# First attention steps with five steps' inputs loaded at once, low parts of the first weights made by accumulating transfers, second weights split in place

### Which function is being tuned?

```
for t in range(S):                       # attention
    state = alpha[:, :, t, :, None] * state + einsum('bhd,bhe->bhde', k[:, :, t], v[:, :, t])
    y[:, :, t] = einsum('bhd,bhde->bhe', q[:, :, t], state)

h = x @ w_in                             # first layer, rational activation
P = a[0] + a[1] * h + a[2] * h**2 + a[3] * h**3
Q = 1.0 + abs(b[0]) * abs(h) + abs(b[1]) * h**2
x = (P / (Q + 1e-06)) @ w_out

h = x @ w_in2                            # second layer, mish
sp = where(h > 20.0, h, log1p(exp(minimum(h, 20.0))))
out = (h * tanh(sp)) @ w_out2
```

### What was edited?

- Each step's alpha, k and q now come as 112 whole partitions in one transfer each (the host fills the 16 unused rows with ones), and steps 0 to 4 have input buffers of their own: step 0 and steps from 5 on in LD, steps 1 to 4 in T, with their values in V and T. Steps 0 to 3 also write their output into places of their own (GH and GL for steps 1 to 3).
- The reciprocal of the decay is built in QK instead of RS, and the order of VectorE, ScalarE and TensorE in steps 0 to 4 is rewritten.
- The first layer's raw weights land directly in the place of WH. ScalarE rounds them in place, writes the negative of the high part to WL, and GpSimd issues a second transfer of the same raw weights that adds to WL in memory. The first 9 chunks are split before the block loop, the other 7 during blocks 0 to 11.
- The second layer's raw weights land directly in the place of WL, one chunk as soon as the block that last reads it is summed. They are split between blocks 88 and 108.
- Blocks 80 to 95 get a loop of their own by pairs, with five PSUM banks for h instead of two.
- The second layer's output product has the features on the partitions (9 matmuls of 512 columns a block instead of 12 of 384), and the host transposes the result.

The core of the diff:

```diff
+EARLY = 5
+FREE = BLOCKS - FB
+FIRST = 9
+SPLITS1 = {0: (9, 10), 4: (11, 12), 8: (13, 14, 15)}
+SPLITS2 = {88: (0,), 90: (1,), 92: (2,), 94: (3, 4), 96: (5, 6), 98: (7,), 100: (8, 9), 102: (10,), 104: (11, 12),
+           106: (13, 14), 108: (15,)}
...
+        RAW = nc.alloc_sbuf_tensor_at("RAW", [P, FB, WCH], F32, offset=w_at)
+        LOW = nc.alloc_sbuf_tensor_at("LOW", [P, FB, WCH], F32, offset=w_at + 4 * FB * WCH)
...
+        def arrived(c):
+
+            if 0 < c < EARLY:
+                return T[:, (c - 1) * 3 * TILE:c * 3 * TILE].rearrange("p (a n) -> p a n", a=3)
+            return LD[:, :, :]
...
         def h_bank(n):
-            return bank[3 + n % 2] if n < BLOCKS else bank[4 + n % 4]
+            if n < FREE:
+                return bank[3 + n % 2]
+            return bank[3 + (n - FREE) % 5] if n < BLOCKS else bank[4 + n % 4]
...
-            for f in range(FB):
-                e.wait_ge(S["w_high"], f + 1)
-                e.tensor_tensor(WL[:, f, :], raw1(f), WH[:, f, :].bitcast(F32),
-                                ALU.subtract).then_inc(S["w_low1"], 1)
+            def add_raw(f):
+                e.wait_ge(S["w_neg"], f + 1)
+                e.dma_start(WL[:, f, :], w[0, f], accum_op=ALU.add).then_inc(s_wl[f], 16)
+
+            for f in range(FIRST):
+                add_raw(f)
...
-                for i, p in HALVES:
-                    e.dma_start(LD[p:p + DH, 0, :], akq[c, i, :, 0:TILE]).then_inc(S["alpha"], 16)
+                e.dma_start(arrived(c)[0:ROWS, 0, :], akq[c, :, 0:TILE]).then_inc(s_a[c % EARLY], 16)
...
+            def load_w(m, f):
+                if m:
+                    e.wait_ge(S["summed"], BLOCKS - FB + f + 1)
+                e.dma_start((LOW if m else RAW)[:, f, :], w[m, f]).then_inc(s_w[f], 16)
...
             def x_high(c):
                 i = c // SPT
                 e.wait_ge(S["y_made"], c + 1)
-                if c:
+                if c >= SPT:
                     e.wait_ge(S["x_laid"], 96 * c)
...
             def split_w(m, f):
...
+                e.wait_ge(s_w[f], 16 * (m + 1))
+                e.activation(WH[:, f, :], (LOW if m else RAW)[:, f, :], ACT.Copy).then_inc(S["w_high"], 1)
+                if not m:
+                    e.wait_ge(S["w_high"], f + 1)
+                    e.activation(WL[:, f, :], WH[:, f, :].bitcast(F32), ACT.Copy, scale=-1.0).then_inc(S["w_neg"], 1)
...
             def rational(n):
...
-                else:
-                    e.wait_ge(S["w_low1"], FB)
...
+            for f in range(4):
+                e.dma_start(RAW[:, f, :], w[0, f]).then_inc(s_w[f], 16)
             e.preload_act_table_set("natural_log_exp_and_others")
...
             scan(0)
             scan(1)
+            decayed_k(0)
+            newton_a(0)
+            newton_b(0)
+            decayed_q(0)
             for c in range(SPT + 1):
-                newton_a(c)
-                decayed_k(c)
-                newton_b(c)
...
-                decayed_q(c)
-                decayed_state(c)
-                scan(c + 2)
-                if c:
-                    x_low(c - 1)
-                mask(c, 1)
-                mask(c, 0)
+                scan(c + 2)
+                mask(c, 1)
+                mask(c, 0)
+                if c < SPT:
+                    decayed_k(c + 1)
+                    newton_a(c + 1)
+                    newton_b(c + 1)
+                    if c == SPT - 1:
+                        x_low(c)
+                    decayed_state(c + 1)
+                    decayed_q(c + 1)
+                    if c < SPT - 1:
+                        x_low(c)
...
+            for n in range(FREE, BLOCKS, 2):
+                correction(n - 2)
+                quotient(n - 2)
+                corrected(n - 2)
+                for f in SPLITS2.get(n - 2, ()):
+                    w_low(f)
+                numerator(n)
+                numerator(n + 1)
+                g_low(n - 2)
```

More of the change, by code:

```diff
@@ L108, in work, with values, values_arrived, outputs @@
             return [T[:, (first + 2 * i) * TILE:(first + 2 * i + width) * TILE] for i in range(WORK)]
[L110 to L120, removed]
+        def arrived(c):
+            if 0 < c < EARLY:
+                return T[:, (c - 1) * 3 * TILE:c * 3 * TILE].rearrange("p (a n) -> p a n", a=3)
+            return LD[:, :, :]
+        def values(c):
+            if VB <= c < EARLY:
+                first = 3 * (EARLY - 1) * TILE + (c - VB) * D_MODEL
+                return T[:, first:first + D_MODEL]
+            return V[:, c % VB, :]
+        def values_arrived(c):
+            return s_v[c % EARLY], 16 * (c // EARLY + 1)
         X2R = QK[:, :, :, :].rearrange("p b a n -> p (b a n)")
         def h_bank(n):
-            return bank[3 + n % 2] if n < BLOCKS else bank[4 + n % 4]
+            if n < FREE:
+                return bank[3 + n % 2]
+            return bank[3 + (n - FREE) % 5] if n < BLOCKS else bank[4 + n % 4]
         Y4 = Y.rearrange("p (a n) -> p a n", a=PAIRS)
+        def outputs(c):
+            if 0 < c < SPT:
+                return (GH, GH, GL)[c - 1][:, (0, 2, 0)[c - 1]:(2, 4, 2)[c - 1], :].rearrange(
+                    "p a (j s n) -> p (a j) s n", j=2, s=2)
+            return XA[:, :, :, :]
         def x_place(c):
             b, t = (c // SPT) % 2, slice((c % SPT) * STEP, (c % SPT + 1) * STEP)
+            xa = outputs(c)
             for i, p in HALVES:
-                yield X[i * DH:(i + 1) * DH, b, :, :, t], XA[p:p + DH, 0:KT, :, :]
-                yield X[2 * DH:P, b, i, :, t], XA[p:p + 32, KT, :, :]
-                yield X[2 * DH + 16 * i:2 * DH + 16 * (i + 1), b, 2, :, t], XA[p + 32:p + DH, KT, :, :]
+                yield X[i * DH:(i + 1) * DH, b, :, :, t], xa[p:p + DH, 0:KT, :, :]
+                yield X[2 * DH:P, b, i, :, t], xa[p:p + 32, KT, :, :]
+                yield X[2 * DH + 16 * i:2 * DH + 16 * (i + 1), b, 2, :, t], xa[p + 32:p + DH, KT, :, :]
         def g_parts(n):
@@ L159, in pool_program @@
                 e.wait_ge(S["h_k"], n + 1)
-                if n % 4 == 0 and SPT + n // SPT + 1 < STEPS:
+                if n >= FREE:
+                    e.wait_ge(S["g_made"], n // 2)
+                elif n % 4 == 0 and n < FREE - SPT:
                     e.wait_ge(S["decayed_q"], SPT + n // SPT + 2)
@@ L163, in pool_program @@
                     e.wait_ge(S["z_made"], n // 2)
-                elif n % 4 == 1 and SPT + n // SPT < STEPS:
+                elif n % 4 == 1:
                     e.wait_ge(S["x_low"], SPT + n // SPT + 1)
-                elif n % 4 == 1:
-                    e.wait_ge(S["g_made"], n // 2)
                 elif n % 4 == 2:
                     e.wait_ge(S["z_made"], n // 2)
-                elif n % 4 == 3:
+                else:
                     e.wait_ge(S["g_made"], n // 2)
                 e.tensor_tensor(t2, t2, t1, ALU.mult).then_inc(S["q_made"], 1)
+                for f in SPLITS1.get(n - 3, ()):
+                    add_raw(f)
@@ L182, in load_kq @@
             def load_kq(c):
-                e.wait_ge(S["one_ld"], 1)
-                if c >= 1:
+                if c == EARLY:
+                    e.wait_ge(S["decayed_kt"], 1)
+                    e.wait_ge(S["decayed_q"], 1)
+                elif c > EARLY:
                     e.wait_ge(S["decayed_kt"], c)
                     e.wait_ge(S["decayed_q"], c)
-                for i, p in HALVES:
-                    e.dma_start(LD[p:p + DH, 1:3, :].rearrange("p a n -> p (a n)"),
-                                akq[c, i, :, TILE:3 * TILE]).then_inc(S["kq"], 16)
+                e.dma_start(arrived(c)[0:ROWS, 1:3, :].rearrange("p a n -> p (a n)"),
+                            akq[c, :, TILE:3 * TILE]).then_inc(s_kq[c % EARLY], 16)
@@ L191, in load_v @@
             def load_v(c):
[L192 to L196, removed]
+                if c >= EARLY:
+                    before = c - VB if c >= EARLY + VB else c % VB
+                    e.wait_ge(S["y_made"], before + 1)
+                    e.wait_ge(S["state_made"], left(before))
@@ L198, in lay_x @@
+                e.dma_start(values(c), v[c]).then_inc(s_v[c % EARLY], 16)
             def lay_x(c):
@@ L201, in lay_x @@
                     e.dma_start(to.bitcast(F32), of.bitcast(F32)).then_inc(S["x_laid"], 16)
[L203 to L206, removed]
+            def load_w(m, f):
+                if m:
+                    e.wait_ge(S["summed"], BLOCKS - FB + f + 1)
+                e.dma_start((LOW if m else RAW)[:, f, :], w[m, f]).then_inc(s_w[f], 16)
             load_alpha(0)
+            load_kq(0)
             load_alpha(1)
-            load_kq(0)
             load_v(0)
-            load_w1(0)
+            load_kq(1)
             load_alpha(2)
-            load_w1(1)
-            load_w1(2)
-            e.dma_start(CF[:, :], coef.to_broadcast([P, 6])).then_inc(S["coef"], 16)
[L217 to L220, removed]
-                if c:
[L222 to L225, removed]
-                if c:
```

(156 more changed lines are left out.)

119 lines of the change are left out of this document (48 added, 71 removed).

### What does the profiler show before the change?

One profiled execution on the slowest core, in us unless ns is written; L12 is line 12 of the kernel. 1 busy time (PEld: TensorE's weight loads), 2 busy tenths in 40 slices (PEclk: granted clock), 3 DMA queues, 4 the chain that ended last, 5 costly groups with the idle time before them and its releaser, 6 DMA issues.

```text
span 989.9 us, 14700 instructions
## 1 busy us (share of the span) xinstructions
PE 930.9 (94%) x5392; PEld 789.9 (80%) x5392; DVE 897.6 (91%) x1027; ACT 655.4 (66%) x820; POOL 161.0 (16%) x124
## 2 busy tenths in 40 slices
PE   5588999999999999999997879999999999999997
PEld 5566788778788778878775669999999999999996
DVE  5889999999999999998888798999999999999995
ACT  3448878888787887787878774565555555655552
POOL 4552232222222222223222200000000000000000
PEclk8769999999999999999999999999999999999999
DMA  6662222222322322210222221010010010000000
GB/s 188 195 161 56 57 65 49 56 65 59 95 49 49 104 49 69 76 41 17 81 96 79 80 74 55 1 63 2 1 64 1 1 65 1 31 2 1 33 1 32
DMA packets 40055, 56.01 MB, mean 57 GB/s; under 512 B 5168, under 2 KB 29744, under 8 KB 39984
## 3 DMA queue, kind: packets, MB, share of 16 engines
q1 hardware_dynamic: 39984, 55.07, 20.4%
HBM read 36.18 MB, written 9.44 MB: 46 GB/s over the span
## 4 chain that ended last, share of the span: by engine, by line
PE 75%; DVE 7%; ACT 6%; issue 5%; DMA 3%; POOL 2%; SPq 1%; DVEq 0%; ACTq 0%; POOLq 0%
PE PS L356 12%; PE PS L357 11%; PE PS L358 11%; PE PS L383 7%; PE PS L385 7%; PE PS L384 6%; PE PS L375 5%; PE PS L377 5%; PE PS L376 5%; PE PS L334 2%; PE PS L320 2%; DVE T L728 1%; PE PS L292 1%; DMA LD<-akq 1%; DVE T L718 1%
## 5 line engine op out<-in xcount | busy, mean ns | idle before, releaser
L356 PE MATMUL PS<-X,WH 128*128 128x512 f32 x576 | 232.9, 404 | 14.6 <-DVE T L689 11.7
L358 PE MATMUL PS<-X,WL 128*128 128x512 f32 x576 | 228.3, 396 | 0.0
L357 PE MATMUL PS<-X,WH 128*128 128x512 f32 x576 | 227.9, 396 | 0.0
L508 ACT ACTIVATE GH<-T 128x1024 fp32r<-128x1024 f32 x96 | 101.6, 1058 | 126.6 <-DVE T L728 126.4
L172 POOL TENSOR_TENSOR T<-T 128x512 f32<-128x512 f32 x96 | 125.1, 1304 | 364.4 <-DVE T L718 156.5
L356 PEld LDWEIGHTS PS<-X,WH 128*128 128x128 f32 x576 | 109.5, 190 | 41.9 <-issue 21.3
L383 PE MATMUL PS<-WH,GH 128*128 128x384 f32 x384 | 130.3, 339 | 7.3 <-issue 5.8
L385 PE MATMUL PS<-WH,GL 128*128 128x384 f32 x384 | 130.2, 339 | 0.0
L384 PE MATMUL PS<-WL,GH 128*128 128x384 f32 x384 | 129.7, 338 | 0.0
L358 PEld LDWEIGHTS PS<-X,WL 128*128 128x128 f32 x576 | 109.1, 189 | 23.8
L357 PEld LDWEIGHTS PS<-X,WH 128*128 128x128 f32 x576 | 109.6, 190 | 19.0
(11 more groups left out here) (65 smaller groups left out, 1430.0 us busy)
## 6 DMA issues: line engine op xcount, KB each, us to landing
LD<-akq SPq DMA_DIRECT2D x48, 192.0 KB, 3.5
X<-XA SPq DMA_DIRECT2D x48, 144.0 KB, 2.7
T<-w SPq DMA_DIRECT2D x16, 384.0 KB, 6.6
LD<-w SPq DMA_DIRECT2D x16, 384.0 KB, 3.0
LD<-akq SPq DMA_DIRECT2D x48, 96.0 KB, 2.2
V<-v SPq DMA_DIRECT2D x24, 192.0 KB, 3.4
x<-XO SPq DMA_DIRECT2D x6, 768.0 KB, 3.8
QK<-x SPq DMA_DIRECT2D x6, 768.0 KB, 5.0
```

The lines of the kernel that those rows point to most:

```text
L356: e.matmul(h, WH[:, f, wk], XH[:, b, k, :], start=k == 0, stop=False)
L357: e.matmul(h, WH[:, f, wk], XL[:, b, k, :], start=False, stop=False)
L358: last = e.matmul(h, WL[:, f, wk], XH[:, b, k, :], start=False, stop=k == KT - 1)
```

### How long did it take before?

| quantity | before |
|---|---|
| median of 3 runs | 987.88 us (987.13 to 990.36) |
| the profiled execution's own time | 991.62 us |
| its span in the profile | 989.9 us |
| TensorE matmul busy (PE) | 930.9 us, 94% |
| VectorE busy (DVE) | 897.6 us, 91% |
| ScalarE busy (ACT) | 655.4 us, 66% |
| GpSimd busy (POOL) | 161.0 us, 16% |
| moved by DMA | 56.01 MB, mean 57 GB/s |

### What happened to the run time?

The kernel now needs 1.6% less time.

| | before | after |
|---|---|---|
| median | 987.9 us (987.1 to 990.4) | 972.7 us (971.3 to 974.7) |
| ratio, 95% interval | | 0.9843 (0.9819 to 0.9868) |
| the profiled execution's own time, span | 991.62 us, 989.9 us | 971.28 us, 969.5 us |
| DMA bytes | 56.01 MB | 64.62 MB |
| read from HBM | 36.18 MB | 44.83 MB |

The change made the kernel 15.2 us faster, less than half of the 34 us forecast, and 0.7 us above the upper end of the range. Gains read from their traces therefore add up to some 5 us too much, and a stage's gain may be too high by up to that.

The account below looks back on a forecast made before the run. TensorE was taken to set the pace over nearly the whole span, with gains mainly where it idles. Start 18 us, passage 14 us and second layer 2 us sum to 34 us, from 987.9 to 954 us, between 936 and 972 us.

Parts of the forecast that it names:

- The start: First 72 us: without the wait for all sixteen low parts, block 0 begins near 50 to 54 us; 18 us gained.
- The step that failed: At the start: more than 10 MB must land by block 0, taking as long as the steps at 188 to 195 GB/s.
- The other term: At the start: a chain of four steps, 8 us each from VectorE operations, after a start near 14 us.
- The way to the other side: Blocks 0 to 15 wait about 4 us each for low parts, 64 us against 34 gained: 1018 us; chance of slower 0.06.
- The passage: Between the layers: five banks for h and raw weights not passing through LD return most of TensorE's idle time; 14 us.
- The second layer: Output product: twelve matmuls of 384 columns take 2.10 us, nine of 512 take 2.08; 2 us over 96 blocks at most.

### Why was the prediction right in its sign and wrong in its size?

**The main cause of the shortfall.** The start of the kernel is bounded by transfers, and the change adds to them. Making the low parts by a second, accumulating transfer takes the subtractions off GpSimd, but it reads each weight chunk twice: 3.54 MB more in the first 66 us, on DMA engines whose queues' shares then summed to 102%. With the nine early accumulating transfers left out, so that nine low parts stay unfinished, the kernel took 957.7 us instead of 972.7 us, and block 0 began at 50.7 us instead of 65.5 us; these 15 us are most of the 18.7 us by which the forecast was too low. Times of kernels measured in different sets, as these two, compare to some 2 us. The Trainium skill says on its page "DMA: Bandwidth & Descriptors", under "Issuing engines are not separate DMA queues", that transfers issued by different engines run on the same 16 DMA engines and interleave. The traces agree: the alpha of step 6, which SyncE issues, landed at 57.6 us with GpSimd's nine transfers and at 42.8 us without them.

**The start: 18 us forecast, 5.5 us at block 0, 1.5 us by block 80.** The step that failed is the sentence that more than 10 MB must land by about 50 us and that this takes as long as the four steps. It put nothing on the second pass and took the rate of before. With the second pass left out, block 0 began at 50.7 us, within the 50 to 54 us forecast, and by then 13.0 MB had moved at 255 GB/s: more bytes at a higher rate than assumed, so that even there the time came out partly by luck. With it, 17.57 MB moved in the first 66 us at 266 GB/s: the rate was better than assumed, the amount worse. The other term, four steps of 8 us each, was too large: VectorE ran them in 5.9 us each, and step 3 was through at 37 us. Had only the compute bounded the start, block 0 would have come near 42 us, an estimate from these 37 us and the forecast's 5 us for laying the last x.

**The way to the other side.** The forecast named accumulating transfers so slow, or crowding out the step inputs so much, that blocks 0 to 15 wait for their low parts, and priced this at 4 us for each of sixteen blocks, 64 us, as an unlikely case. Half of it came about: the step inputs were crowded out. The other half did not: TensorE waited for no transfer of a low part between 60 and 240 us. The price is 15 us, once, before block 0, and it cancels most of the gain at the start instead of turning the sign.

**Order or volume.** With all work kept and only the queue rearranged (the last x and the next alpha ahead of two weight chunks, a scan behind a mask) the kernel took 968.1 us. So this order is worth some 5 us (4.6 by the times) and the volume 15: TensorE then stood 13.7 us waiting for the laying of x, where it had waited 19.6 us behind VectorE's scan.

**What was given back.** The gain at block 0 was not kept whole: blocks 0 to 12 took 59.5 us before and 62.8 us after. The windows from 72 to 130 us show ScalarE as the engine that filled up, first before, then after (us; busy of PE, PEld, DVE, ACT, POOL; clock; DMA share; GB/s):

```profile
72.00:130.00 58.00, 51.50 (x338) 39.93 (x338) 54.66 (x76) 46.80 (x63) 15.45 (x12) 0.97 0.27 62
```

```profile
72.00:130.00 58.00, 48.59 (x317) 37.93 (x317) 53.09 (x73) 53.93 (x73) 18.88 (x17) 0.97 0.45 89
```

ScalarE goes from 46.8 to 53.9 us of 58, by the copies and the negations of the seven chunks that are split inside the loop. That these cause the loss is argued from these rows; no run moved them. The loss shows also without the early accumulating transfers (63.3 us for the same blocks), so it does not hang on when block 0 begins. A further 2 us went between blocks 12 and 60 and 1.4 us came back by block 76; no run shows why.

**The passage: 14 us forecast, about 10.6 us measured.** About 1.4 us of them belong to the new output product, whose first 20 blocks lie in the stretch: with the old product put back the kernel took 164.9 us from block 80 to block 116, against 163.5 us. The size was nearly right; the reason that the forecast gave was not the one. It credited five banks and weights that land in place. With two banks put back the kernel took 975.6 us, with the weights through the small buffer again 973.9 us: 2.9 and 1.2 us of 10.6, the second no more than sets of runs differ by. What is left is the loop of its own for blocks 80 to 95 with the splits placed anew, or an overlap in which either of the two suffices. The traces point to the splits, though no run undid them alone: 6.7 of the 10.6 us came in blocks 88 to 95, where VectorE made eight of the sixteen low parts before, 0.95 us each, and makes three now. The small buffer did cost time with the old splits: ScalarE waited 4.6 us for raw weights between 480 and 565 us before, and 0.8 us when the buffer alone was put back. The cause stays open.

**The second layer: at most 2 us forecast, 8 us measured.** The term was mis-sized. The forecast compared twelve matmuls of 384 columns (2.10 us) with nine of 512 at the spacing that the trace of before showed (0.231 us). It took that spacing for a constant. With the new product all 512-column matmuls start 0.227 us apart, those into h too, and a block takes 4.08 us instead of 4.19. With the old product put back the kernel took 980.9 us, 8.2 us more, and the spacing was 0.231 us again. That this term came out 6 us better than forecast hides as much of the shortfall at the start.

### What carries over to other kernels?

When work moves from an engine to a transfer, add its bytes to the stretch in which it runs, at the rate and share of that stretch: a stretch that looks compute-bound because it is badly ordered may be transfer-bound once the order is mended. In a queue that issues in order, put what the next step waits for ahead of bulk loads; but order moves only a part of a saturated stretch, and volume has to go as well. A start-to-start distance read from one mix of instructions need not hold in another, so a term that multiplies it by a hundred blocks deserves a range of its own.

### What did the runs show of the hardware that was not expected?

- The packets of transfers that add in memory took 1.5 times the engine time of plain copies of the same bytes from the same queue: 18.3 against 12.0 us for 3.54 MB. The other queues' packets took longer beside the copies, so that the rate of all queues differed by 2% only (266 and 271 GB/s).
- Issuing can become slow while the DMA engines are full. Six small transfers that lay x took SyncE 9.64 us between 39.6 and 49.2 us, one of them 4.9 us, where the six of a step took 3.9 to 5.1 us before. It is not slow throughout: the issue behind them took 0.58 us at a DMA share of 1.11, and no run shows what makes the difference. The timeline of SyncE in the changed kernel:

```profile
39.60 9.64 SPq L229 DMA_DIRECT2D X<-GH  x6
49.29 0.58 SPq L207 DMA_DIRECT2D LD<-akq  x1
```

- VectorE's operations on two SBUF inputs were about three times as long while GpSimd subtracted weights. The groups of VectorE before, from 12 to 72 us (line, operation, shapes, count, busy us, mean ns, idle before):

```profile
L623 DVE TENSOR_TENSOR QK<-LD,DEC 112x512 f32<-112x512 f32 x5 | 10.6, 2129 | 2.5 <-DMA LD<-akq 2.5
L636 DVE SCALAR_TENSOR_TENSOR RS<-QK,RS 112x512 f32<-112x512 f32 x6 | 10.5, 1756 | 0.0
```

and after, from 12 to 38 us, where GpSimd only issues transfers:

```profile
L665 DVE SCALAR_TENSOR_TENSOR QK<-RS,QK 112x512 f32<-112x512 f32 x5 | 3.5, 692 | 0.2
...
L652 DVE TENSOR_TENSOR QK<-T,DEC 112x512 f32<-112x512 f32 x4 | 2.7, 680 | 0.0
```

  The product of k and the decay fell from 2.13 to 0.68 us, the second Newton step from 1.76 to 0.69 us. The trace of before shows the same Newton step both ways, at 24.23 us while GpSimd stood idle and at 32.98 us beside its subtractions:

```profile
24.23 0.68 DVE L636 SCALAR_TENSOR_TENSOR RS<-QK,RS 112x512 f32<-112x512 f32 x1
...
32.98 2.29 DVE L636 SCALAR_TENSOR_TENSOR RS<-QK,RS 112x512 f32<-112x512 f32 x1
```

```profile
28.47 6.25 POOL L155 TENSOR_TENSOR WL<-T,WH 128x768 fp32r<-128x768 f32 x3 [4.71 <-ACT WH L470]
```

  The Trainium skill, page "SBUF — State Buffer", section "Who interferes with whom", says that a VectorE instruction with two SBUF inputs contends with a GpSimd instruction that reads SBUF. These rows agree with it. The change thus saved VectorE some 14 us on these two groups alone, an estimate from their counts and means, which the forecast did not name. It does not explain why the four steps were faster than estimated, since that estimate took operations of 0.6 to 1.3 us.
- The distance between the starts of 512-column matmuls depended on the product they alternate with: 0.231 us beside 384-column matmuls, 0.227 us among their like, at a granted clock of 1.00 in both (means from 700 to 900 us). No run shows the cause.
